# Pair products on four groups of 32 output rows, and y made in four quarters

### What is the reference?

```python
for t in range(S):
    cur = einsum('bhd,bhe->bhde', u * kt, vt)
    y[:, :, t] = einsum('bhd,bhde->bhe', rt, state + cur)
    state = wt[..., None] * state + einsum('bhd,bhe->bhde', kt, vt)
x = y.transpose(0, 2, 1, 3).reshape(B * S, H * D)
x = (sigmoid(x @ moe_w_gate) * (x @ moe_w_val)) @ moe_w_out
return relu(x @ moe2_w_in) ** 2 @ moe2_w_out
```

### What does the change do?

Level 6 is cut in two blocks of 32 key steps per batch. Levels 6, 5 and 4 go to PSUM partitions 0, 32, 64 and 96 in turn (level 4 uses 16 partitions of each 32), batch by batch or two batches at a time, and the columns of FAR are divided among the levels anew. `pair_level` now does all batches of a level, and levels run in the order 6, 5, 4. `take_far` follows the new places: two copies of 64 partitions for level 6 and four of 32 for level 5, in place of one and two. In `attend` every product into y is made as four, each for 32 query steps.

```diff
@@
+        def far_64(b0, b1):
+            return slice(128 * (b0 % 2), 128 * (b0 % 2) + 128 * (b1 - b0))
+        def far_32(b0, b1):
+            return slice(256 + 64 * (b0 % 2), 256 + 64 * (b0 % 2) + 64 * (b1 - b0))
+        def far_16(b0, b1):
+            return slice(384 + 32 * b0, 384 + 32 * b1)
@@
-            def pair_level(l, b):
+            def pair_level(l):
                 h = 1 << l
-                if l >= 4:
-                    for i in range(HALF // h):
-                        last = mm(psum[far_rows(l, i), FAR, far_cols(l, i, b, b + 1)],
-                                  ks[l][:, b, h * i:h * (i + 1)], rz[l][:, b, :, h * i:h * (i + 1)],
-                                  start=True, stop=True)
+                def pair(place, b, s0, s1, t0, t1):
+                    return mm(place, ks[l][:, b, s0:s1], rz[l][:, b, :, t0:t1], start=True, stop=True)
+                if l == 6:
+                    for odd in range(2):
+                        for q in range(4):
+                            b, s0 = q // 2 * 2 + odd, q % 2 * 32
+                            last = pair(psum[32 * q:32 * q + 32, FAR, far_64(b, b + 1)], b, s0, s0 + 32, 0, h)
+                elif l == 5:
+                    for odd in range(2):
+                        for q in range(4):
+                            b, s0 = q % 2 * 2 + odd, q // 2 * h
+                            last = pair(psum[32 * q:32 * q + 32, FAR, far_32(b, b + 1)], b, s0, s0 + h, s0, s0 + h)
+                elif l == 4:
+                    for b in range(B):
+                        for q in range(4):
+                            last = pair(psum[32 * q:32 * q + h, FAR, far_16(b, b + 1)], b, h * q, h * q + h,
+                                        h * q, h * q + h)
@@
-                for l in (4, 5, 6):
-                    for b in range(B):
-                        pair_level(l, b)
+                for l in (6, 5, 4):
+                    pair_level(l)
@@
                 for b in range(B):
-                    y = psum[:, bank, b * HD:(b + 1) * HD]
-                    mm(y, rd_of(n)[:, b, :], state[:, g, b, :], start=True, stop=False, skip_group_check=True)
+                    for q in range(4):
+                        rows = slice(32 * q, 32 * q + 32)
+                        mm(psum[rows, bank, b * HD:(b + 1) * HD], rd_of(n)[:, b, rows], state[:, g, b, :],
+                           start=True, stop=False, skip_group_check=True)
                     for h in range(2):
-                        last = mm(y[:, h * D:(h + 1) * D], att[:, b, h, :], vn[:, g % 2, b, h * D:(h + 1) * D],
-                                  start=False, stop=True, skip_group_check=True)
+                        for q in range(4):
+                            rows = slice(32 * q, 32 * q + 32)
+                            last = mm(psum[rows, bank, b * HD + h * D:b * HD + (h + 1) * D], att[:, b, h, rows],
+                                      vn[:, g % 2, b, h * D:(h + 1) * D],
+                                      start=False, stop=True, skip_group_check=True)
@@
-                for l in (6, 5):
-                    h = 1 << l
-                    for i in range(HALF // h):
-                        t = 2 * h * i + h
-                        last = copy(att[2 * h * i:t, :, :, t:t + h].rearrange("p b h t -> p (b h) t"),
-                                    psum[far_rows(l, i), FAR, far_cols(l, i, 0, B)].rearrange(
-                                        "p (x t) -> p x t", x=2 * B))
+                for b in range(0, B, 2):
+                    copy(att[0:64, b:b + 2, :, 64:128].rearrange("p b h t -> p (b h) t"),
+                         psum[32 * b:32 * b + 64, FAR, far_64(b, b + 2)].rearrange("p (x t) -> p x t", x=4))
+                for i in range(2):
+                    for b in range(0, B, 2):
+                        q = 2 * i + b // 2
+                        last = copy(att[64 * i:64 * i + 32, b:b + 2, :, 64 * i + 32:64 * i + 64].rearrange(
+                                        "p b h t -> p (b h) t"),
+                                    psum[32 * q:32 * q + 32, FAR, far_32(b, b + 2)].rearrange(
+                                        "p (x t) -> p x t", x=4))
```

More of the change, by code:

```diff
@@ L610, in transpose_block @@
                 last.then_inc(done, 1)
-            def pair_level(l, b):
+            def pair_level(l):
                 h = 1 << l
-                if l >= 4:
-                    for i in range(HALF // h):
-                        last = mm(psum[far_rows(l, i), FAR, far_cols(l, i, b, b + 1)],
-                                  ks[l][:, b, h * i:h * (i + 1)], rz[l][:, b, :, h * i:h * (i + 1)],
-                                  start=True, stop=True)
-                else:
[L621 to L626, removed]
+                def pair(place, b, s0, s1, t0, t1):
[15 more added lines that the diff above has]
+                                        h * q, h * q + h)
+                else:
+                    for b in range(B):
+                        for q in range(4):
+                            at_col = (l - 2) * 128 + b * 32
+                            last = pair(psum[32 * q:32 * q + 32, MISC, at_col:at_col + 32].rearrange(
+                                            "p (h t) -> p h t", h=2),
+                                        b, 32 * q, 32 * q + 32, 16 * q, 16 * q + 16)
                 return last
@@ L631, in pair_levels @@
                 at_least(pe, far_ready, n)
-                for l in (4, 5, 6):
-                    for b in range(B):
-                        pair_level(l, b)
+                for l in (6, 5, 4):
+                    pair_level(l)
                 at_least(pe, sup.sem, sup.after(n - 1, 3))
                 for l in (2, 3):
-                    for b in range(B):
-                        last = pair_level(l, b)
+                    last = pair_level(l)
                 last.then_inc(lev_done, 1)
@@ L1290, in near_weights @@
                     nc.vector.tensor_copy(att[2 * h * i:t, :, :, t:t + h].rearrange("p b h t -> p (b h) t"),
-                                          psum[far_rows(4, i), FAR, far_cols(4, i, 0, B)].rearrange(
+                                          psum[2 * h * i:t, FAR, far_16(0, B)].rearrange(
                                               "p (x t) -> p x t", x=2 * B)).then_inc(near.sem, 1)
```

### What does the profiler show before the change?

One profiled execution on the slowest core, in us unless ns is written; L12 is line 12 of the kernel. 1 busy time (PEld: TensorE's weight loads), 2 busy tenths in 40 slices (PEclk: granted clock), 3 DMA queues, 4 the chain that ended last, 5 costly groups with the idle time before them and its releaser, 6 DMA issues.

```text
span 1140.5 us, 21816 instructions
## 1 busy us (share of the span) xinstructions
PE 1094.3 (96%) x8248; PEld 952.2 (83%) x8248; DVE 670.6 (59%) x1726; ACT 501.0 (44%) x1055; POOL 22.9 (2%) x54
## 2 busy tenths in 40 slices
PE   4898999999999999999999999999999999999996
PEld 3887778888878887888888888899999999999995
DVE  5876897777767776776875544433333334333332
ACT  3653665555555545444545534433333333233322
POOL 3310000000000000000000000000000000000000
PEclk9978999999999999999999999999999999999999
DMA  4521111211111111111210070100102010020100
GB/s 154 181 83 35 36 36 36 64 36 40 43 55 43 42 48 52 46 46 37 64 36 15 4 270 5 56 1 1 56 1 56 1 56 1 1 55 0 28 0 28
DMA packets 63573, 52.68 MB, mean 46 GB/s; under 512 B 27120, under 2 KB 55920, under 8 KB 63472
## 3 DMA queue, kind: packets, MB, share of 16 engines
q1 hardware_dynamic: 63472, 51.32, 14.8%
HBM read 41.88 MB, written 9.44 MB: 45 GB/s over the span
## 4 chain that ended last, share of the span: by engine, by line
PE 87%; DVE 5%; ACT 3%; issue 2%; SPq 1%; DMA 1%; DVEq 0%; ACTq 0%
PE psum L749 24%; PE psum L751 23%; PE psum L750 23%; PE psum L617 4%; PE psum L685 3%; PE psum L683 2%; PE psum L609 2%; PE psum L623 1%; ACT rz L932 1%; PE psum L691 1%; SPq L439 1%; PE psum L645 1%; DVE att L1285 1%; PE psum L671 1%; DVE rd L1253 1%
## 5 line engine op out<-in xcount | busy, mean ns | idle before, releaser
L907 ACT CAST g_hi<-g_full 128x512 fp32r<-128x512 f32 x168 | 104.3, 621 | 211.6 <-DVE g_full L1400 134.7
L749 PE MATMUL psum<-x_hi,w_hi 128*128 128x512 f32 x432 | 176.7, 409 | 2.2 <-issue 1.6
L1450 DVE SCALAR_TENSOR_TENSOR g_full<-psum,g_full 128x512 f32<-128x512 f32 x96 | 66.6, 693 | 184.3 <-ACT g_full L1138 184.3
L751 PE MATMUL psum<-x_hi,w_lo 128*128 128x512 f32 x432 | 169.9, 393 | 0.0
L750 PE MATMUL psum<-x_lo,w_hi 128*128 128x512 f32 x432 | 169.4, 392 | 0.0
L1388 DVE TENSOR_TENSOR g_lo<-g_full,g_hi 128x512 fp32r<-128x512 f32 x168 | 115.8, 689 | 89.3 <-ACT g_hi L907 89.3
L1138 ACT ACTIVATE g_full<-psum 128x512 f32<-128x512 f32 x96 | 57.5, 599 | 194.3 <-PE psum L751 194.3
L749 PE MATMUL psum<-w_hi,g_hi 128*128 128x384 f32 x384 | 129.4, 337 | 0.7 <-DVE g_lo L1388 0.7
L751 PE MATMUL psum<-w_hi,g_lo 128*128 128x384 f32 x384 | 129.5, 337 | 0.0
L750 PE MATMUL psum<-w_lo,g_hi 128*128 128x384 f32 x384 | 129.0, 336 | 0.0
L932 ACT ACTIVATE rz<-rd,head_mask 96x256 f32<-96x256 f32 x220 | 99.9, 502 | 19.9 <-DVE rd L1253 19.7
(11 more groups left out here) (140 smaller groups left out, 1939.7 us busy)
## 6 DMA issues: line engine op xcount, KB each, us to landing
w_raw<-in_moe_w_out SPq DMA_DIRECT2D x7, 768.0 KB, 7.3
vt<-in_v SPq DMA_DIRECT2D x48, 96.0 KB
vn<-in_v SPq DMA_DIRECT2D x48, 96.0 KB, 4.2
x_scratch<-x_out SPq DMA_DIRECT2D x18, 256.0 KB, 2.3
x_in<-x_scratch SPq DMA_DIRECT2D x6, 768.0 KB, 4.3
out_y<-o_sb SPq DMA_DIRECT2D x24, 192.0 KB
rt<-in_r SPq DMA_DIRECT2D x44, 96.0 KB
kt<-in_k SPq DMA_DIRECT2D x44, 96.0 KB
```

The source lines that it names most:

```text
L749: mm(o, a_hi, b_hi, start=first, stop=False, skip_group_check=True)
L751: return mm(o, a_lo, b_hi, start=False, stop=last, skip_group_check=True)
L907: return nc.scalar.copy(hi, src).then_inc(ready, 1)
L1450: nc.vector.scalar_tensor_tensor(g_full[:, f % 2, :], psum[:, h_bank(f), :], 0.0, g_full[:, f % 2, :], op0=ALU.max, op1=MUL).then_inc(q_re ...
```

### What were the times without the change?

| What | Value |
|---|---|
| Median of 3 runs | 1142.77 us (1141.04 to 1143.35) |
| Profiled execution, its own time | 1142.19 us |
| Its span in the profile | 1140.5 us |
| TensorE busy | 1094.3 us, 96% |
| VectorE busy | 670.6 us, 59% |
| ScalarE busy | 501.0 us, 44% |
| Share of TensorE on the chain that ended last | 87% |
| L685, products of `att` and values into y, 384 instructions | 56.7 us busy |
| L683, products of `rd` and the state into y, 176 + 16 | 36.9 + 3.7 us |
| L617, level 6, 64 rows out, 192 instructions | 27.0 us |
| L617, level 5, 32 rows out, 384 instructions | 15.4 us |
| L617, level 4, 16 rows out, 768 instructions | 16.3 us |
| L623, levels 3 and 2, 32 rows out, 1536 instructions | 20.1 us |

### What did the forecast say?

TensorE was taken to bound the steady part: per unit 0.85 us from pair products and 0.9 us from y, 1.75 us over twenty units, give 35 us, the first chunk about nothing; predicted 1108 us, range 1097 to 1124.

### Faster or slower?

The edit saved 3.6% of the run time.

The changed kernel takes 1101.54 us (1100.0 to 1103.59, 4 runs) against 1142.72 us before (4 runs): the ratio is 0.9643, 95% interval 0.9624 to 0.9662. The profiled execution took 1100.0 us.

What follows compares the result with a forecast made beforehand.

Steps and rivals of the forecast that it cites:

- TensorE bounds the woven part, so its savings reach the end: Steady part: TensorE busy 162.75 of 165 us at full clock; a saving there reaches the end if no new wait opens.
- Pair products (the products of the levels) from 2.73 to about 1.9 us per unit: Levels 6, 5 and 4, per unit of head pair: 2.04 us falls to 1.2 us, 0.85 us less.
- Products into y from 2.7 to 1.8 us per unit: Products into y, in quarters: 0.41 + 0.26 us per batch becomes 0.44 us, 0.9 us less per unit.
- The strongest way to be slower: no overlap between the quarters of y: Products into y: 96 instructions take 5.6 us per unit, not 2.7; level 6 serial too, about 1190 us; slower 0.05.
- Six copies out of the pair products' bank cost ScalarE 0.7 us more, mostly in slack: Far copies: three of 1.33 us become six smaller, some 0.7 us more; VectorE's near blocks wait, but most is slack.
- The first chunk gives about nothing, being bound by VectorE and ScalarE: The four units of the first chunk, bound by VectorE and ScalarE, give about nothing.
- my 35: Steady part: twenty units at 1.75 us saved each give 35 us.

### Why was the prediction right, but for the first chunk?

The main cause of the 41 us: products of 32 output rows on four different groups run beside one another in TensorE and take together what one of them takes alone, 43 ns for 48 columns and 85 ns for 96. The old products of all 128 rows into y took 112 ns each on average (0.67 us for the six of a batch), and the old pair products used one or two of the four groups. In the woven part (the chunks whose attention is interleaved with large feed-forward products), where TensorE sets the pace, this took 38.4 us off TensorE's busy time (612.0 to 573.6 us) and 31.7 us off the time. With the quarters of y, TensorE's clock was also down for a shorter time in the first chunk, which runs without large products; that chunk gave another 10.4 us.

- **TensorE bounds the woven part, so its savings reach the end.** Right for the most part: of 38.4 us saved, 31.7 us arrived. The 6.7 us between went into idle time, 10.9 to 17.6 us: 2.7 us in one wait for VectorE's gate product, 1.4 us more in the waits for ScalarE's copies between levels, 1.0 us more in waits of the y products right behind the near blocks (VectorE's copies of the smaller levels), the rest in short waits.
- **Pair products (the products of the levels) from 2.73 to about 1.9 us per unit (one chunk of two heads).** Right: 1.84 us in the unit on the chain, and 1.6 to 2.1 us over the twenty, 1.9 on average. I put a round of four at the time its columns need plus little; the two smallest levels, on four groups already in the old kernel, had shown the pace.
- **Products into y from 2.7 to 1.8 us per unit.** Right in kind, too small in size: from the first of them to the next large product they went from 2.60 to 1.49 us. I put a round of four value products at 55 ns and of four state products at 110 ns; they took 43 and 85 ns. That is what a single product of that width costs when all go to one group of rows (43 and 85 ns), so four for the price of one, with nothing on top. About 0.1 us per unit is lost again ahead of them, where TensorE goes from a large product to the quarters, so a unit's whole gain is 1.0 us.
- **The strongest way to be slower: no overlap between the quarters of y.** It did not come about, and its size per unit was well judged. With the quarters put in an order that keeps each group's products together the kernel took 1183.6 us, slower than before by over 40 us; a unit's y products took 5.1 us, and I had put them at 5.6.
- **Six copies out of the pair products' bank cost ScalarE 0.7 us more, mostly in slack.** Right: 0.5 us more (1.81 against 1.33). In the woven part the y products waited right behind VectorE's near blocks, which follow these copies, for 1.2 us in all against 0.3 before; with the pair products and copies alone it was 1.8 us, with the quarters of y alone 0.3.
- **The first chunk gives about nothing, being bound by VectorE and ScalarE.** This step failed. It ended at 91.7 instead of 102.1 us. I read it as a chain of the other two engines and did not read the clock there, which was on the page: from its second unit's y products on TensorE ran at half its clock for some ten microseconds, slowly enough to lead the chain of work, which from 54.7 to 70.8 us held TensorE's work alone. With only the quarters of y in the old kernel the chunk ended at 91.2 us at a clock of 0.96; with only the new pair products it ended at 105.8 us at 0.83. And in a profiled execution of the old kernel in which added products filled the wait ahead of y and the clock stayed up, the way from the second unit's y products to the woven part took 38.4 us, beside 47.4 before and 38.0 after the change. So it is the clock and not the shorter products as such that gave some 9 us.

The forecast, 1108 us, was 6.5 us too high for these reasons: 10.4 us in the first chunk that I counted as nothing, less the 3.3 us by which the woven part's 31.7 us fell short of my 35. The two misses go opposite ways, so some of the closeness is luck. Within the 35 two more did so: the products into y gave more than I counted, and the 6.7 us of new idle time I had put at nothing.

The Trainium skill, in "TensorE: Matmul & The Clock Gate", Part 3 on packing small matmuls, states that products whose outputs lie in different groups of 32 partitions run concurrently, some 4 ns apart at their starts. The traces agree that they run concurrently: sixteen value instructions take 0.17 us on four groups, 10.6 ns each on average, and start 43 ns apart on one. Within a round of four the trace has them 6 to 8 ns apart at their starts, not 4.

Left open: why the clock was down for so much less time with the quarters of y. It fell behind y products with either kind, after waits of about 2 us or more: in the old kernel and in the one with the new pair products alone it then stayed down for 7 to 14 us each time, and in every kernel with quarters for less than 4 us each time. In the changed kernel it held behind the second and third unit's y products, after waits of 2.7 us, and fell behind the fourth's, after one of 1.9 us. That the y products are short is not the reason by itself: with the quarters made one group after another they took 5.1 us a unit, and the clock still came back in less than 4 us.

Also open is what held the old products into y at 112 ns, with 48 columns as with 96. Their weight loads, of 128 columns, start 112 ns apart too, but no run changed the load alone. For the pair products the order of the groups was not tested.

The two halves of the change alone gave 8.6 and 24.7 us, 33.3 together, against the old kernel's runs beside them (1141.91 us), where both gave 41. Part of what is missing is the clock: with the pair products alone the first chunk became 3.7 us longer, and in the woven part too TensorE was at the lower level for longer, some 11 us against 6.

### What carries over to other kernels?

Where TensorE sets the pace and a product has few columns (48 and 96 here), try cutting it into four of 32 output rows, and let consecutive instructions go to different groups: the order is as important as the cut, since with the same quarters of y in the other order this kernel took 1183.6 us and not 1101.5. A pattern that the kernel already has elsewhere, here the smallest levels, gives the pace to reckon with. Before calling a stretch bound by other engines, look at TensorE's granted clock in it, and at what leads the chain there.

### What did the runs show of the hardware that was not expected?

- Four instructions of float32 products on four groups of output rows take together what one takes alone: 43 ns for 48 columns and 85 ns for 96, with weights loaded for each. One of all 128 output rows takes 112 ns on average, so more than its four quarters together.
- After tiled products the first large product starts later: the last sixteen value instructions begin at 456.11 us and need 0.17 us, and the next large product starts at 456.39 us, 0.28 us later. The way in costs as much: 0.32 us from the last large product to the first quarter, against 0.23 between large products. So some 0.1 us is lost at each of the two changes.
- In the first chunk the clock of the kernel before fell after a wait of 2.2 us ahead of the second unit's y products, and that of the changed kernel stayed up after one of 2.7 us at the same place and fell after one of 1.9 us two units later. The length of the wait alone does not decide it.
